# Reading TensorE's streaming operands from the last column to the first in all split products

**Profile.** The page is one execution under the profiler, slowest core; times in us unless marked ns, Lnnn a source line. Parts: engine busy times, 40 slices in busy tenths (PEclk is TensorE's granted clock), DMA queues, the critical chain, the costliest instruction groups (busy, mean ns, idle before and its releaser), DMA issues.

```text
span 2046.5 us, 40259 instructions
## 1 busy us (share of the span) xinstructions
PE 2010.9 (98%) x16048; PEld 1671.2 (82%) x16048; DVE 1353.4 (66%) x2123; ACT 793.3 (39%) x1454; POOL 604.5 (30%) x873
## 2 busy tenths in 40 slices
PE   7899999999999999999999999999999999999999
PEld 5699999999887778778878888888877888888887
DVE  4677777773676877786686556655667565565556
ACT  4555555553434333333433333333334333333322
POOL 2476776770574777780030000000020000000000
PEclk9999999999999999999999999999999999999999
DMA  9443343331377677774434444343443344444442
GB/s 219 98 124 107 112 126 109 109 97 29 102 241 244 216 257 255 250 266 162 173 124 159 148 155 157 127 173 132 154 142 134 131 164 157 147 153 136 161 135 94
DMA packets 118522, 316.11 MB, mean 154 GB/s; under 512 B 11857, under 2 KB 45553, under 8 KB 118337
## 3 DMA queue, kind: packets, MB, share of 16 engines
q1 hardware_dynamic: 102432, 259.07, 39.3%
q0 software_dynamic: 14944, 53.68, 7.6%
q10 hardware_dynamic: 960, 0.79, 0.2%
HBM read 239.87 MB, written 71.27 MB: 152 GB/s over the span
## 4 chain that ended last, share of the span: by engine, by line
PE 92%; DVE 4%; issue 2%; ACT 1%; DMA 0%; SPq 0%; POOL 0%; DVEq 0%; ACTq 0%
PE ps L1601 23%; PE ps L1602 23%; PE ps L1603 23%; PE ps L1405 5%; PE ps L1407 4%; PE ps L1406 4%; PE ps L1478 3%; PE ps L1428 2%; PE ps L1517 1%; PE ps L1519 1%; DVE xs_lo L1103 1%; DVE tb L1291 1%; DVE tb L1328 1%; PE ps L1500 1%; PE ps L1440 0%
## 5 line engine op out<-in xcount | busy, mean ns | idle before, releaser
L1018 ACT ACTIVATE h_hi<-tb 128x512 fp32r<-128x512 f32 x378 | 239.2, 633 | 611.1 <-DVE tb L1328 577.8
L1602 PE MATMUL ps<-h_lo,w 128*128 128x512 f32 x1152 | 454.4, 394 | 0.0
L1603 PE MATMUL ps<-h_hi,w 128*128 128x512 f32 x1152 | 452.0, 392 | 0.0
L1601 PE MATMUL ps<-h_hi,w 128*128 128x512 f32 x1152 | 450.2, 391 | 0.2 <-DVE h_lo L1296 0.2
L818 ACT ACTIVATE tb<-ps 128x512 f32<-128x512 f32 x378 | 225.4, 596 | 351.3 <-PE ps L1603 343.9
L1296 DVE SCALAR_TENSOR_TENSOR h_lo<-tb,h_hi 128x512 fp32r<-128x512 f32 x382 | 272.6, 740 | 84.1 <-ACT h_hi L1018 81.1
L1291 DVE TENSOR_TENSOR tb<-ps,tb 128x512 f32<-128x512 f32 x252 | 173.2, 687 | 184.0 <-PE ps L1603 183.3
L1287 DVE TENSOR_TENSOR tb<-tb,ps 128x512 f32<-128x512 f32 x252 | 172.4, 686 | 181.3 <-PE ps L1603 181.2
L1328 DVE SCALAR_TENSOR_TENSOR tb<-tb,Pb 128x512 f32<-128x512 f32 x348 | 257.9, 741 | 25.0 <-DVE tb L1291 0.9
L1601 PEld LDWEIGHTS ps<-h_hi,w 128*128 128x128 f32 x1152 | 216.1, 188 | 53.5 <-issue 2.6
L1602 PEld LDWEIGHTS ps<-h_lo,w 128*128 128x128 f32 x1152 | 215.9, 187 | 50.0
(11 more groups left out here) (158 smaller groups left out, 3286.5 us busy)
## 6 DMA issues: line engine op xcount, KB each, us to landing
early<-w_rows SPq DMA_DIRECT2D x63, 1024.0 KB, 5.6
late<-w_rows SPq DMA_DIRECT2D x63, 896.0 KB, 5.1
w<-w_rows SPq DMA_DIRECT2D x128, 384.0 KB, 4.4
w_rows<-batch POOLq DMA_DIRECT2D x105, 384.0 KB, 3.2
w_rows<-w SPq DMA_DIRECT2D x64, 384.0 KB, 3.2
Pb<-p_rows SPq DMA_DIRECT2D x24, 512.0 KB, 6.0
w_raw<-w POOLq DMA_DIRECT2D x16, 576.0 KB, 5.4
w_raw<-w SPq DMA_DIRECT2D x16, 576.0 KB, 6.1
```

What stands on the lines that cost most here:

```text
L1018: nc.scalar.activation(h_hi[:, slot_of(G, b), :], tb[:, t_of(G, b), :], ACT.Relu).then_inc(h_hi_made, 1)
L1601: mm(o, w_hi, x_hi, start=start, stop=False, skip_group_check=True)
L1602: mm(o, w_hi, x_lo, start=False, stop=False, skip_group_check=True)
L1603: return mm(o, w_lo, x_hi, start=False, stop=stop, skip_group_check=True)
```

**Starting point.**

| what | value |
| --- | --- |
| time, median of 3 runs | 2046.91 us (2045.16 to 2049.43) |
| profiled execution: its own time | 2048.3 us |
| profiled execution: span | 2046.5 us |
| granted TensorE clock, mean | 0.998 |
| TensorE matmul busy | 2010.9 us, 98% of the span |
| TensorE weight load busy | 1671.2 us, 82% |
| VectorE busy | 1353.4 us, 66% |
| ScalarE busy | 793.3 us, 39% |
| GpSimd busy | 604.5 us, 30% |

**Task.**

```python
# attention: r, k, v, w are (4, 8, 768, 48)
for t in range(S):
    cur = einsum('bhd,bhe->bhde', u[None] * kt, vt)
    y[:, :, t] = einsum('bhd,bhde->bhe', rt, state + cur)
    state = wt[:, :, :, None] * state + einsum('bhd,bhe->bhde', kt, vt)

# MLP: 3072 tokens, d_model 384, d_ff 1024
a = x @ w1
b = x @ w2
x = (a * b @ w3) @ w_out

# experts: E = 8, w1 (8, 384, 1024), w2 (8, 1024, 384)
P = exp(x @ w_gate - max)
for _ in range(8):
    P /= P.sum(1, keepdims=True) + 1e-09
    P /= P.sum(0, keepdims=True) + 1e-09
    P *= N / E
for e in range(E):
    h = maximum(x @ w1[e], 0.0)
    out += P[:, e:e + 1] * (h @ w2[e])
```

**Patch.**

`falling(t)` is `t[:, ::-1]`: the same tile, with its last axis read from the last element to the first. It is put around the streaming operand (x high and x low) of the split products in `go_up`, `go_down`, `multiply`, `multiply_first` and `project`. A product whose stream is read in falling order writes its output columns in falling order of tokens. So `ab` and `h` lie in falling order, the second product of each pair reads them in falling order again, and its output lies in rising order. The scaling of h by P reads `Pb` in falling order as well. Nothing else is changed: no instruction, tile or wait is added or taken away.

```diff
+        falling = lambda t: t[:, ::-1]

# scale (VectorE)
-                ve.scalar_tensor_tensor(out=t, in0=what, scalar=0.0, in1=Pb[k % PB][:, 1 - b % 2, :],
+                ve.scalar_tensor_tensor(out=t, in0=what, scalar=0.0, in1=falling(Pb[k % PB][:, 1 - b % 2, :]),
                                         op0=ALU.max, op1=ALU.mult).then_inc(scaled, 1)

# go_up
                         last = split_product(o, wab_hi[:, m, k, cols], wab_lo[:, m, k, cols],
-                                             x01[u % 2][:, 0, k, :], x01[u % 2][:, 1, k, :], k == 0, k == KD - 1)
+                                             falling(x01[u % 2][:, 0, k, :]), falling(x01[u % 2][:, 1, k, :]), k == 0, k == KD - 1)

# go_down
-                    last = split_product(x2_ps(d), W_hi[:, f, cols], W_lo[:, f, cols], ab_hi[:, n % 2, :], ab_lo[:, n % 2, :],
+                    last = split_product(x2_ps(d), W_hi[:, f, cols], W_lo[:, f, cols], falling(ab_hi[:, n % 2, :]), falling(ab_lo[:, n % 2, :]),
                                          f == 0 and d != 1, f == NF - 1, shared=True)

# multiply
-                triple(bank_of(p), w[:, 0, i, :], w[:, 1, i, :], xs_hi[:, p, :], xs_lo[:, p, :], p in (S1, R1, Q1, Q0, Q5), True).then_inc(multiplied, 1)
+                triple(bank_of(p), w[:, 0, i, :], w[:, 1, i, :], falling(xs_hi[:, p, :]), falling(xs_lo[:, p, :]), p in (S1, R1, Q1, Q0, Q5), True).then_inc(multiplied, 1)

# multiply_first
-                    triple(S_ps if T else R_ps, first_hi[:, w, :], first_lo[:, w, :], xs_hi[:, p, :], xs_lo[:, p, :],
+                    triple(S_ps if T else R_ps, first_hi[:, w, :], first_lo[:, w, :], falling(xs_hi[:, p, :]), falling(xs_lo[:, p, :]),

# project
-                triple(ps[:, y_bank(T, d), :], w2[:, m % W2_RING, 0, cols], w2[:, m % W2_RING, 1, cols], h_hi[:, slot, :], h_lo[:, slot, :],
+                triple(ps[:, y_bank(T, d), :], w2[:, m % W2_RING, 0, cols], w2[:, m % W2_RING, 1, cols], falling(h_hi[:, slot, :]), falling(h_lo[:, slot, :]),
                        f == first and v != UNSCALED, f == last).then_inc(projected, 1)
```

**Predicted.** The prediction took TensorE's product count times pace as the bound; gains of 6.3 us on long and 1.3 us on short products sum to 7.6 us, 2046.9 - 7.6 = 2039 us, range 2000 to 2066.

**After the run.** Run time went up by 0.59%.

The changed kernel takes 2060.17 us (median of 4 runs, 2058.43 to 2060.87) where the kernel before takes 2048.17 us (4 runs, 2045.16 to 2049.89): ratio 1.0059, 95% interval 1.0041 to 1.0076. It is slower by 12 us. The instructions are the same 40,259, and 16,048 matmuls in both.

The account below looks back on a forecast made before the run.

Parts of the forecast that it names:

- TensorE sets the end: Whole kernel: TensorE is busy for 98% of the span; its three split-product lines hold 69% of the chain that ended last.
- the number of products times their pace: TensorE, 1200 to 1600 us: busy for 399.10 of 400 us at clock 1.00, so product count times pace gives the time.
- no instruction is added: Whole kernel: the change adds and removes no instruction; it turns 6,345 products of 512 columns and 2,592 of 256.
- Reading the pace from starts: Split products on TensorE: 26 steps of 512 columns at 231.5 ns each, 14 steps of 256 columns at 120.0 ns each.
- the split of the 18 ns: Each long product: about 8.5 ns fixed, plus 0.019 ns a column (9.7 ns in 512) above the 2.4 GHz cycle.
- the 114 us: Split products: the gain if all 18 ns above the cycle went, which the prediction thought unlikely.
- the sign of the term: Split products: a guessed gain of 1 ns a long and 0.5 ns a short product, 7.6 us; chance of faster 0.43.
- The strongest way to the other side: Falling stream reads start later or meet weight loads more: 3 ns long, 1.5 ns short, 23 us, 2070 us; slower 0.27.
- the side that got the least weight: Whole kernel: the slower outcome, given a chance of 0.27 against 0.43 faster and 0.30 the same.
- The backward read of P by VectorE: 348 scalings of 741 ns read Pb backwards; VectorE, 66% busy, has room, so nothing was counted.

**Why the prediction was wrong.**

The main cause of the 12 us: at the places where this kernel has its tiles, the 6,345 matmuls of 512 columns follow one another more slowly when their streams are read in falling order. The steps from start to start after them sum to 1499.7 us where they summed to 1487.7 us, +12.0 of 12.7 us between the first and last matmul of the two traces. It is the direction together with the places of streams and weights, not the direction alone. Moving the weight tiles, the streamed tiles or both by 32 bytes gave these times:

| distance of streams and weights, modulo 64 bytes | rising | falling | falling - rising | the same in the steps of 512 columns |
| --- | --- | --- | --- | --- |
| 0, both at 32 behind a multiple (as here) | 2048.17 us | 2060.17 us | +12.0 us | 1499.7 - 1487.7 = +12.0 us |
| 0, both at a multiple of 64 | 2048.97 us | 2060.51 us | +11.5 us | 1502.3 - 1491.3 = +11.0 us |
| 32, weights moved | 2054.75 us | 2056.03 us | +1.3 us | 1496.7 - 1493.7 = +3.0 us |
| 32, streams moved | not run | 2055.72 us | | 1495.6 falling |

With distance 0 the rising order is the better of the two by 12 us; with the weights moved they are 1.3 us apart, mostly because the rising kernel lost 7 us. So a fixed price of falling reads is excluded. Of the combinations that ran, rising with distance 0 is the fastest and falling with distance 0 the slowest. The distance sorts the times, but not the single steps: in the original places the products that stream h hold 7.3 us of the gap and those that stream xs, the sums of x, 4.7 us, and with both moved h holds 0.6 us and xs 10.5 us.

Point by point:

- That TensorE sets the end was right. It is 98% busy in both kernels, at a granted clock of 1.00 from 1200 to 1600 us, and no wait of TensorE changed by more than 2 us.
- That the time is the number of products times their pace was right, and so was that no instruction is added.
- Reading the pace from starts (231.5 ns for 512 columns, 120.0 for 256) was right for the long products: their undisturbed steps have a mean of 231.4 ns over the whole trace, 18 ns above 512 cycles of 2.4 GHz. The short ones have a mean of 118.9 ns, so that the split of the 18 ns into a part for each product and a part for each column hangs on which stretch is read. And the 114 us named for a gain of all 18 ns count the long products alone; the short ones' 13 ns above the cycle would add 34 us.
- The step that failed is the sign of the term: 1 ns less for each long product and 0.5 ns less for each short one, 7.6 us of gain. It was a guess: no row before showed such a gain, and no run after. What ran was about 2.5 ns more for an undisturbed long product (231.4 to 233.9) and nothing for a short one (mean 118.9 ns in both, x0 slower by 2.2 ns and x1 faster by 1.7).
- Falling reads did make some steps steadier. The step from the product of xs high to that of xs low (early weights) takes 240.7 to 240.9 ns at each of eight tiles, where rising it took 229.3 to 239.9. But steady did not mean short: the steady value is above all eight of the old ones.
- The strongest way to the other side had the right sign: falling reads that start later or meet the weight load more often, at 3 ns a long product and 1.5 ns a short one, 23 us. No run shows which of these two it is. The long ones lost 2.5 ns undisturbed, and with the longer steps counted in 12.0 us / 6345 = 1.9 ns; the short ones, with their longer steps counted in, lost on average 0.3 ns (0.7 us / 2592). Its 2070 us lay outside the prediction's own range. The measured time lies within the range that was given, 2000 to 2066 us, but on the side that got the least weight.
- The backward read of P by VectorE was counted as nothing, and it is: 740 ns against 741.

What the Trainium skill says bears on this in two places. "TensorE: Matmul & The Clock Gate", section "Step-by-step: what each phase is for", has two independent read ports, one for the stream and one for the weights, and says that loading the next weights does not take read bandwidth from the running matmul. Moving only the weights by 32 bytes took the rising kernel from 2047.92 to 2054.75 us, moving the streams as well brought it to 2048.97 us, and the weight loads of the long products took 188 ns on average each time. So here the pace of the streams depends on where the weights lie, and the measurement decides. The same page, section "Back-to-back issue gap", gives about 216 ns for 512 columns as the gap of an isolated matmul and about 131 ns for each in a sustained stream of weight loads and matmuls; these traces, with one load for each product, show 231.4 and 233.9 ns, above both, and again the measurement decides.

What stays open: the mechanism by which the two reads disturb each other, and whether it is the reads at all that do. The runs show that the time depends on the places of streams and weights together with the direction of the stream. All moves were of 32 bytes, so they show two distances and not that 64 bytes is the period. They also show that the effect carries over from one product to the next: with only h and ab falling, the products of xs became faster by 5.3 us with their own operands as before. No trace shows in which order a weight load reads its columns, and a kernel whose weights are read the other way was not run. The rising kernel with only the streams moved was not run either.

**What to carry to other kernels.**

Where TensorE never waits, the step between starts is the quantity to read, and a change that keeps every instruction can still move it by one per cent. The count of matmuls in a fixed stretch (1,726 against 1,710 in 400 us) shows it faster than any mean duration. The place of the streams, the place of the weights and the direction are one setting together: a new direction has to be measured at every placement, since the placement that suited one (2048 us) was among the two worst that ran for the other (2060 us). Paces of single kinds of product do not carry over from one kernel to another, so a change of a part has to be measured, not summed.

**What the runs showed of the hardware.**

- A float32r product of 512 columns with its own weight load took 224 to 241 ns from start to start in nearly all undisturbed steps of the two traces, at a granted clock of 1.00 from 1200 to 1600 us, where 512 cycles of 2.4 GHz are 213 ns.
- A move of all weights by 32 bytes made the rising kernel slower by 0.39% (interval 0.24 to 0.54%); a move of weights and streams together by 32 bytes by 0.11% (0.02 to 0.21%).
- The step of xs high before xs low (with the early weights) differed by 10.6 ns among eight tiles with rising streams, and by 0.2 ns with falling ones. With streams and weights both moved by 32 bytes the rising spread was 2 ns (230.8 to 232.8), the falling one 0.3 ns (232.4 to 232.7).
- VectorE read a float32 operand of 512 elements backwards in the same time, 740 ns.
